# Second expert's weight splits taken out of the router units; output-order one-hot rows built between slots

## What was changed

No piece of the second expert is split among the units any more. ScalarE makes all 16 high parts right after the last unit. VectorE makes 8 low parts (9 before) ahead of the first slot's work, and the other 8 after the position sum and the low part of h of slot 0. The one-hot rows and products that give the order of the output rows, which VectorE made in slot 0, it now makes between slots 5 and 6; the loop over the slots is cut in two for that.

```diff
--- before.py
+++ after.py
@@ -320,7 +320,7 @@
         UNITS = [(c, k) for c in range(GROUPS) for k in range(KD)]
         FIRST_LATE = (B - 1) * KD
         assert 4 * E * KD == P
-        U_SPLIT, EARLY = 13, 7
+        ORDER_AT = 6
 
         def unit_width(c):
             return min(4, TT - 4 * c) * P
@@ -687,8 +687,6 @@
                     if u >= XB:
                         act.wait_ge(s_rL, (u - XB) // KD + 1)
                     act.activation(xTr[:, u % XB, 0:w], bank(RT_B[0], w), copy).then_inc(s_rTc[0], 1)
-                if u >= U_SPLIT and u - U_SPLIT < EARLY:
-                    expert1_hi(u - U_SPLIT)
 
 
             attn_P1(DUOS - 1, 3)
@@ -696,7 +694,7 @@
             attn_P1(DUOS - 1, 4)
             for u in range(1, len(UNITS)):
                 unit(u)
-            for n in range(EARLY, PIECES):
+            for n in range(PIECES):
                 expert1_hi(n)
             act.wait_ge(s_dl, 1)
             act.activation(el[:, :, :], dl[:, :, :], ACT.Exp).then_inc(s_exps, 1)
@@ -913,8 +911,6 @@
                     if u >= XB:
                         dve.wait_ge(s_rL, (u - XB) // KD + 1)
                     dve.tensor_copy(xTr[:, u % XB, 0:w], bank(RT_B[1], w)).then_inc(s_rTc[1], 1)
-                if u >= U_SPLIT and u - U_SPLIT < EARLY:
-                    expert1_lo(u - U_SPLIT)
 
 
             attn_P2(DUOS - 1, 3)
@@ -1091,17 +1087,21 @@
                     slot_y(s - 1)
                     slot_htl(s)
 
-            for n in range(EARLY, PIECES):
+            for n in range(HALF):
                 expert1_lo(n)
             slot(0, first=True)
 
             position(posf[:, :], exc[:, :, :])
+            slot_htl(0)
+            for n in range(HALF, PIECES):
+                expert1_lo(n)
+            last = dve.value_load(table[0:1, 4, 0:1], min_val=TT - 1, max_val=SLOTS - 1)
+            with dve.Fori(1, ORDER_AT) as s:
+                slot(s)
             by_tile(posf[:, :], ohq2, TT)
             times(rhs_o, ohq2, TT, [idh[:, :], idl[:, :]])
             by_row(ohr2)
-            slot_htl(0)
-            last = dve.value_load(table[0:1, 4, 0:1], min_val=TT - 1, max_val=SLOTS - 1)
-            with dve.Fori(1, SLOTS) as s:
+            with dve.Fori(ORDER_AT, SLOTS) as s:
                 with dve.If(s <= last):
                     slot(s)
```

## What the kernel has to compute

```python
def reference(**kwargs):
    ...
    x = attn_out.transpose(0, 2, 1, 3).reshape(B * S, H * D)     # 2176 rows x 512: 4 x (32 global + 512 local)
    # 8 experts, each 512 x 1024 x 512
    logits = x @ w_gate
    e_idx = np.argmax(logits, axis=1)
    probs = softmax(logits)
    gate_w = probs[np.arange(N), e_idx]
    eom = 1.0 / (1.0 + np.exp(-(x @ w_output_gate)))
    for e in range(E):
        mask = e_idx == e
        h = np.maximum(x[mask] @ w1[e], 0.0)
        out[mask] = gate_w[mask, None] * eom[mask, e, None] * (h @ w2[e])
    # last layer: 512 x 2048 x 512
    h = out @ w_in
    g = np.where(h > 0.0, h, np.exp(np.minimum(h, 0.0)) - 1.0)
    return g @ w_out
```

## The kernel as it stood

| what | value |
|---|---|
| time, median of 3 | 876.28 us (876.2 to 876.51) |
| the profiled execution's own time | 873.73 us |
| span of its trace | 872.2 us |
| mean granted TensorE clock | 0.973 of full |
| TensorE matmul busy | 799.8 us (92%) |
| VectorE busy | 434.4 us (50%) |
| ScalarE busy | 409.8 us (47%) |
| chain of waits: share of TensorE | 78% |

### Its profile

One profiled execution on the slowest core, in us unless ns is written; L12 is line 12 of the kernel. 1 busy time (PEld: TensorE's weight loads), 2 busy tenths in 40 slices (PEclk: granted clock), 3 DMA queues, 4 the chain that ended last, 5 costly groups with the idle time before them and its releaser, 6 DMA issues.

```text
span 872.2 us, 17140 instructions
## 1 busy us (share of the span) xinstructions
PE 799.8 (92%) x4939; PEld 656.2 (75%) x4940; DVE 434.4 (50%) x1141; ACT 409.8 (47%) x944; POOL 76.0 (9%) x154
## 2 busy tenths in 40 slices
PE   5888888872999999999999999999999999999995
PEld 3656665651788888887888888888899988888994
DVE  2566566658625366266627654434434433343441
ACT  5678878641125256267516554433343343334342
POOL 6000000000011111111111000100010010001001
PEclk9999999975999999999999999999999999999998
DMA  8677776763114465376716401000010100011000
GB/s 203 140 172 182 165 177 156 221 251 108 37 40 135 137 219 195 103 255 234 245 48 221 130 17 33 37 1 24 25 49 1 49 36 0 12 36 48 0 24 36
DMA packets 112335, 91.67 MB, mean 105 GB/s; under 512 B 79088, under 2 KB 83184, under 8 KB 112304
## 3 DMA queue, kind: packets, MB, share of 16 engines
q1 hardware_dynamic: 106832, 73.97, 29.9%
q0 software_dynamic: 5040, 16.52, 5.4%
q10 hardware_dynamic: 432, 0.79, 0.3%
HBM read 76.04 MB, written 15.20 MB: 105 GB/s over the span
## 4 chain that ended last, share of the span: by engine, by line
PE 78%; SPq 7%; DVE 4%; issue 4%; ACT 4%; DMA 3%; ACTq 0%; POOL 0%; DVEq 0%
PE ps L1444 22%; PE ps L1434 21%; PE ps L1370 13%; PE ps L1391 11%; DMA stage_a<-in_moe_w 2%; SPq L380 2%; PE ps L1380 2%; SPq L376 1%; SPq L378 1%; ACT weights_hi L646 1%; PE ps L1155 1%; SPq L349 1%; PE ps L1352 1%; PE ps L1413 1%; PE ps L1278 1%
## 5 line engine op out<-in xcount | busy, mean ns | idle before, releaser
L780 ACT ACTIVATE h_relu<-ps 128x384 f32<-128x384 f32 (+1 forms) x80 | 42.8, 535 | 164.9 <-DVE h_min L1129 164.9
L1434 PE MATMUL ps<-x2T_hi,weights_hi 128*128 128x384 f32 (+1 forms) x320 | 114.6, 358 | 0.1
L1434 PE MATMUL ps<-x2T_lo,weights_hi 128*128 128x384 f32 (+1 forms) x320 | 114.3, 357 | 0.0
L1434 PE MATMUL ps<-x2T_hi,weights_lo 128*128 128x384 f32 (+1 forms) x320 | 114.2, 357 | 0.0
L1444 PE MATMUL ps<-weights_hi,elu_hi 128*128 128x512 f32 x272 | 108.4, 399 | 0.5 <-DVE weights_lo L872 0.5
L1444 PE MATMUL ps<-weights_hi,elu_lo 128*128 128x512 f32 x272 | 107.2, 394 | 0.0
L1444 PE MATMUL ps<-weights_lo,elu_hi 128*128 128x512 f32 x272 | 107.0, 393 | 0.0
L1133 DVE SCALAR_TENSOR_TENSOR h_relu<-h_min,h_relu 128x384 f32<-128x384 f32 (+1 forms) x80 | 49.0, 612 | 91.1 <-ACT h_min L781 91.1
L1129 DVE TENSOR_SCALAR h_min<-ps 128x384 f32<-128x384 f32 (+1 forms) x80 | 48.7, 609 | 73.2 <-PE ps L1434 73.2
L1136 DVE TENSOR_TENSOR elu_lo<-h_relu,elu_hi 128x384 fp32r<-128x384 f32 (+1 forms) x80 | 49.0, 612 | 50.8 <-ACT elu_hi L783 50.8
L872 DVE TENSOR_TENSOR weights_lo<-stage_a,weights_hi 128x512 f32 (+1 forms) x80 | 51.3, 688 | 43.0 <-ACT weights_hi L646 42.8
(11 more groups left out here) (232 smaller groups left out, 1395.8 us busy)
## 6 DMA issues: line engine op xcount, KB each, us to landing
stage_a<-in_moe_w SPq DMA_DIRECT2D x64, 256.0 KB, 3.6
stage_b<-in_moe_w SPq DMA_DIRECT2D x48, 256.0 KB, 4.7
v_windows<-in_v_l SPq DMA_DIRECT2D x30, 256.0 KB, 3.9
y_sorted<-y_row POOLq DMA_DIRECT2D x20, 256.0 KB, 2.4
q_rows<-in_q_l SPq DMA_DIRECT2D x32, 128.0 KB, 2.7
k_rows<-in_k_l SPq DMA_DIRECT2D x32, 128.0 KB, 2.7
v_rows<-in_v_l SPq DMA_DIRECT2D x16, 256.0 KB, 2.9
x_rows<-x_tiles SPq DMA_DIRECT2D x4, 1024.0 KB, 8.5
```

The source lines that it names most:

```text
L780: act.activation(rl[:, f % 2, 0:w], bank(U_B[f % 2], w), ACT.Relu).then_inc(s_rl, 1)
L1434: a = pe.matmul(bank(U_B[f % 2], w), wt[:, k * F2 + f * P:k * F2 + (f + 1) * P], x[:, k, 0:w], start=(k == 0 and x is x2h[z] and wt is wh) ...
```

## On the chip

The kernel now needs 0.77% less time.

| what | before | after |
|---|---|---|
| median of 11 runs each | 876.28 us | 868.33 us |
| ratio after / before | | 0.9923, 95% interval 0.9904 to 0.9942 |
| the profiled execution's own time | 873.73 us | 867.22 us |
| span of its trace | 872.2 us | 865.7 us |
| mean granted TensorE clock | 0.973 | 0.975 |

The kernel is faster by 0.77%, about 6.7 us of 876.28. One of the eleven runs of after took 1323.96 us at a mean granted clock of 0.561, a slow state; the ratio compares the other ten, whose median is 867.8 us, with the runs of before.

What follows compares the result with a forecast made beforehand. The router's loop of units was taken as the bound: VectorE must copy each group's logits before the next step, then a serial VectorE sort follows. 876.28 - 6.6 + 0.3 = 870.0 us, range 868.6 to 872.2 us.

Steps and rivals of the forecast that it cites:

- 6.6 won in the router: Router's logits copies: without pieces among the units the last copy comes at 188.8 instead of 195.43, 6.6 us off the path.
- 0.3 lost in a second loop: Loop over the slots, cut in two: an allowance of 0.3 us added to the time for the second loop.
- the step that was passed over: TensorE clock: expected to fall a little later than before, with nothing counted for it.
- What was moved in is hidden: Slot 0: eight low pieces take 4.9 us from about 228.0, ending near 234.1, before ScalarE's next high part at 235.01.
- that step: ScalarE behind the units: its sixteen high parts end before the sort needs ScalarE's exponentials, so off the path.
- The output-order rows: VectorE in slot 6: 4.3 us of output-order work fits, as its other work fills little of a twelve-microsecond slot.
- the prediction's premise: Slots behind the router and sort: TensorE is saturated there, so whatever this stretch gains should shift all the rest.
- The strongest way to the other side: Both moved blocks delay TensorE's inputs in their slots: 9.2 us against 6.6 won, 878.9 us; chance of slower 0.02.

## Afterwards

### Why the prediction was right, and the one step it left unnamed

The change makes the kernel faster by 0.77% (ratio 0.9923, interval 0.9904 to 0.9942; 868.33 us, forecast 870.0 with a range of 868.6 to 872.2). The median lies 0.3 us below that range; the ratio applied to the 876.28 us of before gives 869.5 us, inside it. The prediction took 6.3 us off the time of before (6.6 won in the router, 0.3 lost in a second loop), the ratio says 6.7, and the two profiles show 7.2 from the first logits copy to the start of H of slot 1. (H is the first of the expert layer's two products in a slot of 128 tokens.)

**The main cause: low weight pieces on VectorE ahead of the router's logits copies.** VectorE works through its instructions in program order. It waited for ScalarE's high pieces (four waits of 0.54 to 1.70 us, three of them ahead of a logits copy), split each in 0.69 us, and only then copied the logits for which TensorE stood idle, 2.1 and 2.0 us in the two groups with pieces (in the same two groups of after, nothing and 0.45 us). The stretch from the first to the last logits copy took 19.91 us before and 13.01 after. With seven high and seven low pieces put back among the units and all else left as changed, it took 19.79 us and the kernel's ratio was 0.9982. With only the high pieces on ScalarE put back it took 13.01; the low ones can't stand there alone, as each needs its high piece first, so whether it is the splitting or the wait for the high piece that costs more is not shown. The Trainium skill, "Trainium Architecture — The Big Picture", section "Inside one NeuronCore", says that each engine has an instruction stream of its own and meets the others only through semaphores; by that rule a piece that nobody waits for yet can still hold up what stands behind it in its own stream, and the traces agree: 19.91 us with the low pieces, 13.01 us without them.

**The size of that gain.** The prediction took 6.6 us, from a pace of 3.79 us between two undisturbed copies and a guess of 3.4 and 2.3 us for the last two. Measured were 3.80, 3.13 and 2.29 us, so the stretch shrank by 19.91 - 13.01 = 6.90 us. The step held; the term was 0.3 us small.

**The clock: the step that was passed over.** The prediction said that the TensorE clock should fall a little later and that it counted nothing for it. The fall did come later, behind the router instead of in its middle, but the clock was worth more than nothing. The sum came out all the same because the pace it used was one at the full clock, so the clock's share was in it without a name; that is luck as far as the clock goes. That share is large. Before, TensorE idled from 184 to 186 us and ran the last units at a granted clock of 0.50, the 1.2 GHz level. With the pieces left in place and only unused transposes added where it idled, the clock stayed at 2.4 GHz and the router took 17.03 us. So 2.88 us of the 6.90 are the clock and 4.02 us the order of work, each from one profile of each kernel; that kernel as a whole had a ratio of 0.9963 (0.9937 to 0.9990). The Trainium skill, "TensorE: Matmul & The Clock Gate", section "Part 1: The HAM clock gate", says that the throttled state is the default and that activity releases it; the granted clock agrees here, 0.50 behind the idle stretch of before and 1.00 where the transposes filled it. So a piece on VectorE cost twice here: its wait, and the slower matmuls behind the gap.

**What was moved in is hidden.** The prediction had VectorE make the low part of h of slot 0 at 228.0 us, on the time scale of before, and eight low pieces behind it until 234.1, before the next input at 235.0. H of slot 1 started 8.18 us earlier than before; with that added to the times of after, the low part of h came at 228.00 and the pieces ended at 234.05, and VectorE idled 1.55 us behind them. This move was needed once the pieces were out of the units: with all sixteen low parts ahead of slot 0's work instead, and the output-order rows left in slot 0, H of slot 1 started 2.42 us later and the ratio was 0.9948. ScalarE's sixteen high parts ended at 194.1 us; they held its exponentials back to 193.96 us, though their input was ready at 189.75, but VectorE took up the result only at 201.56, so that step held too. With seven pieces left in the units, the move of the others and of the rows is worth 0.03 us up to slot 1.

**The output-order rows.** Forecast as 4.3 us that fit into slot 6; measured 4.3 us from 284.30 us, with TensorE's slots at an unchanged 12.34 us. The move itself brought nothing. With the rows put back into slot 0 it took 47.09 us from the first logits copy to H of slot 1, of which 1.43 us are H of slot 0 taking 8.50 us instead of 7.07 because the lower clock lasted longer; the other 45.66 us are close to the 45.60 of the change, and TensorE had no gap from H of slot 1 to H of slot 2. That is read from one execution; the interval of those runs (0.9885 to 0.9976) alone would not show it.

**The 0.3 us allowed for the second loop** did not appear: H of slot 15 started exactly as much earlier as H of slot 2, 8.16 us. This also bears out the prediction's premise that what the router gains shifts all that follows.

**The strongest way to the other side,** both moved blocks exposed with 9.2 us, did not happen in any slot.

### What to carry to other kernels

Filler is work for a later stage that is placed in an earlier one. Look in the timeline for filler that waits for other filler, by the bracket at the end of its line (a low piece waiting for its high piece), right in front of an operation that TensorE waits for, and put it behind the last such operation: here that gave 6.9 us, while the high pieces could have stayed. Spread what is taken out over later places by the room that each has; half ahead of the first slot and half behind it was free, all in one block ahead of it cost 2.4 us. Where TensorE goes idle for such a reason, read the granted clock of the next stretch too, since it can hold a good part of the loss (2.9 of 6.9 us).

### What the runs showed of the hardware

The same matmuls took very different times by where the clock stood. H of slot 0 took 7.07 to 8.50 us in six profiles, by how soon the full clock came back (a granted clock of 0.50 for about the first 2.8 us in the shortest, 5.9 us in the longest); at the full clock the same 24 matmuls took 5.51 us in later slots. A fall also came behind a short gap: with the output-order rows back in slot 0, 7.36 us for H of slot 1 behind 1.46 us of idle TensorE, where the change itself had the same gap and took 5.78; and in the change's own profile H of slot 15 took 7.36 us behind a wait of 1.9 us for a weight piece, where before the same wait was followed by 5.76. So a gap of one or two microseconds was followed by a fall of the clock in some executions and not in others, and each fall cost H about 1.6 us. The first logits copy, up to which no kernel differs, came at 174.52 to 177.84 us over the seven profiles. This and the falls of the clock could make a good part of the 7.8 us between the eleven runs of before (870.11 to 877.94 us); that wasn't tested. For such a kernel a stretch read with the clock beside it can show what a ratio over a few runs leaves open, as far as one profile of each kernel goes.
